# A mixture-of-experts kernel: the last tile of an expert, the last rows of the first layer, and the reading of row numbers

### What is the reference?

```python
x = attn(q, k, v)            # 2 x 5056 x 256; becomes 10112 rows of 256
def moe(x, ...):             # twice, the second with another gate
    expert_idx = np.argmax(logits, axis=1)         # 8 experts
    for e in range(8):
        mask = expert_idx == e
        h = np.maximum(x[mask] @ w1[e], 0.0)       # 256 -> 1024
        out[mask] = gate_w[mask, None] * (h @ w2[e])   # 1024 -> 256
...
# second layer: logits = x @ w_gate, and the output is also multiplied by sigmoid(x @ w_output_gate)[mask, e]
```

### What was edited?

In layer 0 the last tile of each expert is emitted a second time behind the loop, which runs one iteration less, and the 16 transposes of the next w2 stand between its two halves of w2 products. ScalarE and VectorE do their copies of the transposed w2 ahead of other parts of the weight preparation (ScalarE behind the first weight's high halves, VectorE ahead of everything). The last rows of layer 0 are copied to x_in_even (under the name y_last) and not to y_out, without the wait for the scatter before, and have their own row numbers, y_pos_last. On the sync engine the first two tail rows are read from the plan before the wait for the scatters. ScalarE issues two of its four writes of padding rows before the first take_tail_xT, and two behind it.

```diff
@@ -406,7 +408,7 @@
             i = TAIL_SLOT[m][e]
             eng.dma_start(tail_w2[i], w2_d[m][e]).then_inc(tail_w2_in[i], 16)
 
-        def each_tile(eng, m, before_expert, body, tile, big, next_weights=None):
+        def each_tile(eng, m, before_expert, body, tile, big, next_weights=None, last_body=None):
 
             ahead, behind = next_weights or (None, None)
             eng.reg_mov(tile, TP + 1)
@@ -421,8 +423,12 @@
                         start = before_expert(pair, par, pairs)
                         if ahead:
                             ahead(pair, par, pairs)
-                        with eng.Fori(0, full) as t:
+                        with eng.Fori(0, full - 1 if last_body else full) as t:
                             body(eng.snap(tile), eng.snap(big), pair, par, t, start)
+                            eng.reg_add(tile, tile, 1)
+                            eng.reg_add(big, big, 1)
+                        if last_body:
+                            last_body(eng.snap(tile), eng.snap(big), pair, par, pairs)
                             eng.reg_add(tile, tile, 1)
                             eng.reg_add(big, big, 1)
                         if behind:
...
@@ -494,6 +500,11 @@
                 sp.wait_ge(plan_ready, m + 1)
                 for n in range(2):
                     pad_region(sp, m, SUB * n, padded[n])
+                def tail_rows(n):
+                    return [sp.value_load(plan[m][0:1, TAIL_ROW, e:e + 1], min_val=e * CAP, max_val=e * CAP + TOK)
+                            for e in range(SUB * (n - 1), SUB * n)]
+
+                first_rows = tail_rows(1)
                 if m == 0:
                     for g in range(NG):
                         sp.wait_ge(scattered[g], 16 * G * B)
@@ -505,9 +516,7 @@
                     if n > 2:
                         sp.wait_ge(L.xT_ready, n - 1)
                     sp.wait_ge(padded[n - 1], 16 * SUB * (m + 1))
-                    for i in range(SUB):
-                        e = SUB * (n - 1) + i
-                        row = sp.value_load(plan[m][0:1, TAIL_ROW, e:e + 1], min_val=e * CAP, max_val=e * CAP + TOK)
+                    for i, row in enumerate(first_rows if n == 1 else tail_rows(n)):
                         sp.dma_start(x_of(n)[:, i, :], xbuf[m][bass.ds(row, P), :]).then_inc(L.x_in_even if n % 2 == 0 else L.x_in, 16)
 
                 def w1_used(e):
...
-            def dispatch(n):
+            def dispatch(n, y_out=y_out, y_pos_i=y_pos_i):
...
-                if not isinstance(n, int) or n > 1:
+                if y_out is not y_last and (not isinstance(n, int) or n > 1):
                     hold(pool, L.y_scattered, (n - 1) * (16 * SUB))
...
-            dispatch(pool.snap(tile))
+            dispatch(pool.snap(tile), y_last, y_pos_last)
...
-                for n in range(TP):
+                for n in range(2):
                     pad_region(act, m, SUB * n + 1, padded[n])
                 take_tail_xT(L, 1)
+                for n in range(2, TP):
+                    pad_region(act, m, SUB * n + 1, padded[n])
...
                         split_w1_hi(L, pair + par, 1 - par)
+                        if m == 0:
+                            copy_w2T(2 * pair + (par + 2))
                         split_w2_hi(L, pair + par, 1 - par)
                         if m == 0:
-                            copy_w2T(2 * pair + (par + 2))
...
                     def before_y():
+                        if m == 0:
+                            copy_w2T(2 * pair + (par + 2))
                         split_w1_lo(L, pair * 2 + (par + 1), 1 - par)
                         split_w2_lo(L, pair * 2 + (par + 1), 1 - par, range(DPIECES))
-
-                        if m == 0:
-                            copy_w2T(2 * pair + (par + 2))
...
-                    y_route_2(n_end)
+                    y_route_2(n_end, y_pos_last)
...
@@ -1602,16 +1613,25 @@
                                 y_rank(n)
                         if s == SUB - 1:
                             last.then_inc(L.tile_done, 1)
+                        elif between:
+                            between()
+
+                def last_body(n, big, pair, par, pairs):
+                    def do():
+                        transpose_w2(1 - par, 2 * pair + (par + 2), pair + (par + 1))
+
+                    body(n, big, pair, par, None, None, lambda: unless_last(pe, pair, par, pairs, do))
 
                 def behind(pair, par, pairs):
                     def do():
-                        if m == 0:
-                            transpose_w2(1 - par, 2 * pair + (par + 2), pair + (par + 1))
-                            multiply_w2g(4 * (2 * pair + (par + 2)))
+                        multiply_w2g(4 * (2 * pair + (par + 2)))
 
                     unless_last(pe, pair, par, pairs, do)
 
-                each_tile(pe, m, before_expert, body, tile, big, (None, behind))
+                if m == 0:
+                    each_tile(pe, m, before_expert, body, tile, big, (None, behind), last_body)
+                else:
+                    each_tile(pe, m, before_expert, body, tile, big)
                 if m == 0:
                     y_rank(pe.snap(tile))
                     count(y_seen[:, SUB, :])
```

More of the change, by code:

```diff
@@ L173, in build @@
         y_out = sb("y_out", [P, SUB, ROW])
+        y_last = x_in_even
         y_valid = sb("y_valid", [P, SUB])
@@ L186, in build @@
         y_pos_i = sb("y_pos_i", [P, SUB], I32)
+        y_pos_last = sb("y_pos_last", [P, SUB], I32)
         counts = sb("counts", [P, E])
@@ L1246, in y_route_1, with y_route_2 @@
                     V.tensor_tensor(y_seen[:, 2, :], y_seen[:, 1, :], y_hot[:, 1, :], op=ALU.add).then_inc(y_hot_ready, 1)
-            def y_route_2(n):
+            def y_route_2(n, y_pos_i=y_pos_i):
                 def wait(i):
@@ L1579, in before_expert, with body @@
                     hold(pe, L.w1_split, pair * 2 + (par + 2))
-                def body(n, big, pair, par, t, start):
+                def body(n, big, pair, par, t, start, between=None):
                     pe.wait_ge(L.xT_ready, n + 1)
```

### What did one profiled run look like?

The page is one execution under the profiler, slowest core; times in us unless marked ns, Lnnn a source line. Parts: engine busy times, 40 slices in busy tenths (PEclk is TensorE's granted clock), DMA queues, the critical chain, the costliest instruction groups (busy, mean ns, idle before and its releaser), DMA issues.

```text
span 1330.6 us, 27740 instructions
## 1 busy us (share of the span) xinstructions
PE 1233.4 (93%) x9754; PEld 1205.6 (91%) x9755; DVE 730.2 (55%) x2535; ACT 480.3 (36%) x1138; POOL 327.3 (25%) x461
## 2 busy tenths in 40 slices
PE   7997852999999999999999967999999999999995
PEld 6886752999999999999999966999999999999995
DVE  5678871246666666666666661344444454444454
ACT  6566861232332332333233222332233342233342
POOL 1004774112222122122212221222222222222222
PEclk9999985989999999899999987999999999999998
DMA  8756645833411111011111128611111131111121
GB/s 311 282 189 227 217 168 205 290 123 120 145 49 45 43 42 49 25 40 49 43 38 49 46 97 289 217 48 40 48 48 43 44 102 47 48 48 40 47 97 37
DMA packets 75223, 137.58 MB, mean 103 GB/s; under 512 B 8836, under 2 KB 54799, under 8 KB 74160
## 3 DMA queue, kind: packets, MB, share of 16 engines
q1 hardware_dynamic: 47776, 82.19, 18.8%
q0 software_dynamic: 12288, 31.74, 6.6%
q10 hardware_dynamic: 15120, 23.16, 5.1%
HBM read 101.02 MB, written 38.57 MB: 105 GB/s over the span
## 4 chain that ended last, share of the span: by engine, by line
PE 80%; DMA 1%; issue 1%; POOL 1%; DVE 1%; SPq 0%; POOLq 0%; ACT 0%; DVEq 0%
PE ps L1599 34%; PE ps L1588 34%; PE ps L1526 4%; PE ps L1535 3%; PE ps L1473 3%; POOL dispatched L631 1%; PE ps L1511 1%; DMA dispatched<-y_out,y_pos_i 1%; PE ps L1487 0%; DMA x_in<-dispatched 0%; PE ps L1480 0%; PE ps L1540 0%; DMA dispatched<-arena,pos_i 0%; SPq L510 0%; DVE w_lo L1039 0%
## 5 line engine op out<-in xcount | busy, mean ns | idle before, releaser
L905 ACT ACTIVATE h_hi<-ps 128x256 fp32r<-128x256 f32 x624 | 239.8, 384 | 596.8 <-PE ps L1588 596.8
L1599 PE MATMUL ps<-w_hi,h_hi 128*128 128x272 f32 (+1 forms) x1248 | 364.8, 292 | 0.0
L1599 PE MATMUL ps<-w_hi,h_lo 128*128 128x272 f32 (+1 forms) x1248 | 356.2, 285 | 0.0
L1599 PE MATMUL ps<-w_lo,h_hi 128*128 128x272 f32 (+1 forms) x1248 | 354.9, 284 | 0.0
L1588 PE MATMUL ps<-xT_hi,w_hi 128*128 128x256 f32 x1248 | 353.9, 284 | 0.6 <-issue 0.4
L1588 PE MATMUL ps<-xT_lo,w_hi 128*128 128x256 f32 x1248 | 353.2, 283 | 0.0
L1588 PE MATMUL ps<-xT_hi,w_lo 128*128 128x256 f32 x1248 | 353.1, 283 | 0.0
L1331 DVE SCALAR_TENSOR_TENSOR h_lo<-ps,h_hi 128x256 fp32r<-128x256 f32 x624 | 263.9, 424 | 141.6 <-ACT h_hi L905 128.5
L1588 PEld LDWEIGHTS ps<-xT_hi,w_hi 128*128 128x128 f32 x1248 | 237.3, 190 | 1.1 <-issue 0.6
L1588 PEld LDWEIGHTS ps<-xT_lo,w_hi 128*128 128x128 f32 x1248 | 237.0, 190 | 0.0
L1588 PEld LDWEIGHTS ps<-xT_hi,w_lo 128*128 128x128 f32 x1248 | 236.9, 190 | 0.0
(11 more groups left out here) (236 smaller groups left out, 1529.0 us busy)
## 6 DMA issues: line engine op xcount, KB each, us to landing
x_in<-dispatched SPq DMA_DIRECT2D x80, 264.0 KB, 2.7
raw<-in_moe_w_dram ACTq DMA_DIRECT2D x14, 1024.0 KB, 7.9
arena<-in_moe_w_dram SPq DMA_DIRECT2D x12, 1024.0 KB, 9.7
arena<-in_q_dram SPq DMA_DIRECT2D x13, 640.0 KB, 5.0
arena<-in_k_dram SPq DMA_DIRECT2D x13, 640.0 KB, 6.8
raw<-in_moe_w_dram SPq DMA_DIRECT2D x6, 1024.0 KB, 7.7
v_sb<-in_moe_w_dram SPq DMA_DIRECT2D x6, 1024.0 KB, 5.5
v_sb<-in_v_dram SPq DMA_DIRECT2D x4, 1280.0 KB, 7.3
```

The source lines that it names most:

```text
L905: nc.scalar.activation(h_hi[:, c, :], h_ps(c, SUB * P), ACT.Relu).then_inc(h_hi_ready[c], 1)
L1599: last = T.matmul(big_y_ps(s, width), h_halves[h][:, c, s * P:(s + 1) * P], w2_halves[w][:, par, c, 0:width], start=(c == 0 and at == 0), ...
```

### How long did it take before?

| what | value |
|---|---|
| profiled execution, its own time | 1332.48 us |
| its span in the profile | 1330.6 us |
| PE busy | 1233.4 us (93%) |
| mean granted TensorE clock | 0.967 |
| chain that ended last, PE | 80% of the span |
| switch to the second expert of layer 0: transposes of w2 | 541.05 to 542.84 us |
| same place: w1_lo and the first two parts of w2_lo on VectorE, ahead of its copies | until 543.2 us |
| seam of the layers: VectorE's sum of exponentials of the last rows is ready | 790.73 us |
| seam of the layers: first transposes of layer 1 (line 1473) | 806.74 us |

### What happened to the run time?

Run time went down by 0.51%.

The kernel after takes 1326.17 us, the median of five runs (1325.14 to 1327.45), against 1332.51 us before (also five runs, 1332.16 to 1333.93). The ratio is 0.9949, with a 95% interval of 0.9934 to 0.9964. The forecast was 1323.1 us, between 1319.5 and 1327.0.

The account below looks back on a forecast made before the run. TensorE, with 93% of the span, was taken to bound the kernel. From 1332.5 us, 5.6 us (buffer, row numbers, padding writes) and 3.8 us (switch of experts) came off, giving 1323.1 us, between 1319.5 and 1327.0.

Parts of the forecast that it names:

- The wait for the copies at the switch: At the switch of experts in layer 0: PE's wait of 1.6 us for the copies nearly goes.
- The clock at the switch: Behind line 1511 the clock may still fall: gain 5.5 us if it stays up, 1.5 to 2 if not; 3.8 taken.
- VectorE holding PE in the next tile: At the switch, VectorE's weight work, now closer to the next tile, holds PE about 1 us in the first w1 stage.
- The own buffer: At the seam of the layers: the last rows' copy need not wait for the scatter before, 2.9 us gained.
- The row numbers read early: On the sync engine, reading them early gives about 1.4 us at the seam and 1.0 us at layer 0's start.
- Fewer padding writes ahead of the loads: Ahead of the tail loads, fewer padding writes may give another 0.3 us.
- The way to a slower kernel: PE's sequencer stalls at expert ends, the clock falls, later padding writes delay layer 1's tail weights: 12 us cost, 1335 us.

### Why was the prediction right, and where its terms were off?

The main cause, in two halves. At the switch of experts, moving the next w2's transposes between the two halves of the last tile's products, together with the earlier copies of their result, took the stretch from 24.23 to 20.74 us. At the seam of the layers, the own output buffer and the early reading of row numbers took the time from the last product to the first transposes from 19.17 to 15.17 us. That is 3.5 and 4.0 us of a span that is 7.4 us shorter in the two profiled executions. With only the parts at the switch the stretch there was 20.76 us and the seam as before. At the switch 1.6 us are the wait of TensorE (PE) that went, and 1.9 us come from a shorter stretch at the lower clock, in which chance has a part.

**The wait for the copies at the switch: right.** I said that the wait of 1.6 us would nearly go, and it went. What I did not see is how the two edits hang together. With the transposes behind the tile again and the copies early, the wait was 1.59 us as before. With the transposes in the tile and the copies late, it was 3.3 us and the switch took 25.79 us, longer than before the change.

**The clock at the switch: the mean was near, and partly by luck.** I left open whether the clock would stay up or fall, for 5.5 or for 1.5 to 2 us, and took 3.8. It fell, and the gain was 3.5 us, twice what I gave to that case. The step that failed is that I counted a fall as a fixed loss. PE worked on through all of the slow stretch in both kernels, and the loss went with its length. The gate products (line 1511 before) and the w1 stage behind them take 9.18 us together at the upper clock (3.48 and 5.70). Before, with the clock low for 10.2 us, they took 14.25 us, and after, with 6.8 us, 12.33 us. But the length is not the code's alone. With the old code at the switch it was 6.8 us in one of three traces (switch 22.65 us), and with the new code 3.4 us in one of three (19.23 us). Between traces of equal length, 22.65 and 20.74 us, the gain is 1.9 us, as I had said for a fall. The means of the three traces of each code, 23.7 and 20.2 us, are again 3.5 us apart, and the kernel with the parts at the switch alone was 3.3 us faster (1.7 to 4.8) by its runs. So the change seems to shorten the slow stretch on average, and how much of the 1.9 us beyond the wait is its doing stays open. With sixteen dense, useless matmuls between the gate products the clock stayed up in the one trace taken and the w1 stage took 5.79 us.

**VectorE holding PE in the next tile for about 1 us: wrong.** The chain shows no such wait. Even with the clock up the stage took only 0.1 us more than its plain time (5.79 against 5.70 us).

**The own buffer, 2.9 us: right mechanism, size 2.3 us.** The buffer alone brought the last scatter from 9.94 to 7.65 us after the last product. I left out that GpSimd's copy now runs at the same time as two of VectorE's small operations, which end only when it is done: 1.04 and 0.98 us for two that take 0.38 and 0.32 us when ScalarE does the copy, and took 0.39 and 0.32 us before the change, where no copy ran beside them. With ScalarE the scatter went out 0.45 us sooner. The Trainium skill, page "GPSIMD Engine Reference", section "1. Specifications", says that GpSimd shares its SBUF interfaces with VectorE, with contention for VectorE's instructions in a 2-port perf mode or with two SBUF inputs. The trace agrees for the operation with two inputs in SBUF, with the 0.98 and 0.32 us; in which mode the other ran, no trace here shows.

**The row numbers read early, 1.4 and 1.0 us: right.** From the landing of the last scatter to the issue of the second tail load it took 2.36 us before and 0.92 us after, and 2.35 us in the kernel without the early reads. At the start of layer 0, from the landing to the first transposes, it went from 4.12 to 3.02 us.

**Fewer padding writes ahead of the loads, 0.3 us: not shown.** The tail load took 2.42 us before and 2.14 after. In the other kernels it took 2.09 and 2.13 us with the old padding writes, and 2.32 to 2.65 us with the new ones, so nothing there points to a gain. The edit was not run alone.

**What the sum left out: part of the gain is given back behind a gap.** The tails start at the lower clock, and the clock does not rise earlier by as much as they start earlier. In the traces of before and after, the clock rose 5.2 and 6.2 us behind the first transposes of layer 1, the first w1 products of the tails took 4.62 and 5.07 us, and from the first transposes to the first full tile it was 0.46 us more. At the start of layer 0 the same took 0.45 us of the 1.1 gained. The size is again a matter of the execution: in the four other kernels with the early reads the first w1 products of layer 1's tails took 4.75 to 6.06 us, and the stretch from the switch to layer 1's first full tile was 0.2 to 1.2 us longer than in the profiled execution of after. I forecast 9.4 us in all and 6.3 came by the medians, 7.4 by the spans of the profiled executions. From 9.4 to 7.4 go 0.6 us at the buffer, 0.3 at the switch, 0.9 given back at the two tails and 0.2 in the full tiles of the first expert. The other microsecond is between the profiled execution, the fastest of its five, and the median. The attention stage, the length of the slow stretch and the tails can each account for it, but no trace of a median execution shows which.

The way to a slower kernel that I named did not come: PE's chain has no gap at the branch inside the last tile (the 21 products behind it take 2.75 us, as elsewhere), and in the chain PE does not wait for the tail weights of layer 1.

### What carries over to other kernels?

When work is moved to hide a wait, follow every engine that must serve it: the transposes moved alone made the switch worse, and moved with their copies saved 3.5 us. Price a fall of the clock by how long it lasts and not as a fixed sum, and look at several traces, since the length differed between executions of the same code. Where PE does thin matmuls for some microseconds, try filling them with dense ones. Before an engine is let loose earlier, look at what it will then run beside.

### What did the runs show of the hardware?

The clock of TensorE fell although PE was never idle. In the changed kernel PE was busy for all of the 20.74 us of the switch, and the granted clock was 0.94 from 544 to 546 us and 0.50, its lower level of 1.2 GHz, for the next 6 us. What stood ahead was sixteen transposes, 3.1 us of w2 products and some 3 us of gate products with 16 columns each. With sixteen dense bf16 matmuls of 128x128 among the gate products it was 1.00 throughout, in one trace. The Trainium skill, page "TensorE: Matmul & The Clock Gate", section "What's actually happening", says that the clock depends on how busy the PE has been recently. The busy share of the profile does not foretell this fall, since it was at 100%.

How long the clock stays low differs between executions. With the same code at the switch it was 10.2 and 6.8 us in two executions (the switch took 24.23 and 22.65 us), and 6.8 and 3.4 us in two of the changed code (20.74 and 19.23 us).

The time of the whole kernel varies with the attention stage, which the change does not touch. Its last scatter landed at 221.86 us in one execution, where the granted clock from 100 to 140 us was 0.83, at 220.05 us in another, where it was 0.91, and at 217.7 to 218.4 us in the six others, all at 0.96. That the clock is the cause was not tested. The windows of PE alone, first in the changed kernel and then in the execution at 221.86 us (the column behind the instructions is the clock):

```profile
100.00:140.00 40.00, 29.45 (x227) 0.96 0.67 233
```

```profile
100.00:140.00 40.00, 30.28 (x201) 0.83 0.63 222
```

The time to the first full tile was 292.18 us in the one and 296.88 us in the other, and that hid a gain of 2.0 us at the seam in the kernel's time.
